# A chained linear-attention and mixture kernel: half-by-half interleaving of the attention slot, identity fills by one full-array matmul, and a subtraction moved from GpSimd onto TensorE

## The diff under test

The list of steps is rewritten: the two halves of a step (`both`) are taken apart, and other work stands between them; several `rec`, `pre` and `moe` steps move. The identity matmul that opens a PSUM accumulation in `first` and in every `z` step was four quadrant matmuls (32x32 weights, 256 columns, fp16) and becomes one with the 128x128 identity. In `au`, GpSimd's R <- R - U0 is dropped (with its semaphore); instead TensorE adds U0 to the PSUM bank through a float32 identity matmul of 384 columns ahead of the eight A U0 matmuls, which now accumulate, and VectorE's subtraction from R stays as it was.

```diff
--- before.py
+++ after.py
@@ -189,7 +189,6 @@
         u0_rdy = sem("u0_rdy")
         u0_done = sem("u0_done")
         au_rdy = sem("au_rdy")
-        ru_done = sem("ru_done")
         r2_done = sem("r2_done")
         u2_rdy = sem("u2_rdy")
         u_done = sem("u_done")
@@ -211,71 +210,81 @@
                 if has_next:
                     pre(step, w + 1, 1 - p, which)
 
-            def both(step):
-                for hf in range(2):
-                    lev(step, w, p, hf)
-
-            def up(f):
-                for part in range(2):
-                    moe("up", m, f, part)
-
-            def down(t, *fs):
-                for f in fs:
-                    moe("down", m, t, f)
-
             pre("value", w, p, None)
             n("square")
-            both("first")
+            lev("first", w, p, 0)
             r("u0", 0)
+            lev("first", w, p, 1)
             r("u0", 1)
             moe("weigh", m - 1, 1)
-            up(0)
-            both("y0")
+            lev("y0", w, p, 0)
+            moe("up", m, 0, 0)
             n("norm")
-            moe("low", m, 0)
-            up(1)
+            lev("y0", w, p, 1)
+            moe("up", m, 0, 1)
+            lev("z0", w, p, 0)
+            r("au", 0)
             n("unit", 0)
             n("unit", 1)
-            both("z0")
+            lev("z0", w, p, 1)
+            moe("low", m, 0)
+            moe("up", m, 1, 0)
+            moe("up", m, 1, 1)
+            lev("y1", w, p, 0)
+            r("au", 1)
+            lev("y1", w, p, 1)
             moe("low", m, 1)
-            r("au", 0)
-            both("y1")
-            up(2)
-            both("z1")
+            moe("up", m, 2, 0)
+            lev("z1", w, p, 0)
+            moe("up", m, 2, 1)
+            n("turn", 0)
+            lev("z1", w, p, 1)
+            n("turn", 1)
             moe("low", m, 2)
-            r("au", 1)
-            both("y2")
-            n("turn", 0)
-            n("turn", 1)
-            up(3)
-            both("z2")
+            lev("y2", w, p, 0)
+            r("u2", 0)
+            lev("y2", w, p, 1)
+            r("u2", 1)
+            lev("z2", w, p, 0)
+            n("product", 0)
+            lev("z2", w, p, 1)
+            moe("up", m, 3, 0)
+            moe("up", m, 3, 1)
+            lev("y3", w, p, 0)
+            r("y", 0)
+            lev("y3", w, p, 1)
             moe("low", m, 3)
-            r("u2", 0)
-            n("product", 0)
-            both("y3")
-            r("u2", 1)
-            down(0, 0, 1)
-            both("z3")
-            both("quads")
-            r("y", 0)
-            both("m32y")
             n("product", 1)
+            lev("z3", w, p, 0)
             r("y", 1)
-            both("m32z")
+            lev("z3", w, p, 1)
+            lev("quads", w, p, 0)
+            moe("down", m, 0, 0)
+            moe("down", m, 0, 1)
+            lev("m32y", w, p, 0)
             pre("product_q", w, p, 0)
+            lev("m32y", w, p, 1)
+            lev("quads", w, p, 1)
+            moe("down", m, 0, 2)
             r("s", 0)
-            down(0, 2, 3)
-            both("m64y")
+            lev("m32z", w, p, 0)
+            moe("down", m, 0, 3)
+            r("s", 1)
+            lev("m32z", w, p, 1)
             pre("product_q", w, p, 1)
             moe("weigh", m, 0)
-            r("s", 1)
-            down(1, 0, 1)
+            lev("m64y", w, p, 0)
             rec("z", w, p, 0)
-            both("m64z")
+            moe("down", m, 1, 0)
+            lev("m64y", w, p, 1)
             n("turn_q", 0)
+            moe("down", m, 1, 1)
+            lev("m64z", w, p, 0)
             rec("z", w, p, 1)
+            moe("down", m, 1, 2)
+            lev("m64z", w, p, 1)
             n("turn_q", 1)
-            down(1, 2, 3)
+            moe("down", m, 1, 3)
 
         def run(lev, rec, pre, moe):
             for step, which in (("square", None), ("norm", None), ("unit", 0), ("unit", 1),
@@ -489,16 +498,10 @@
                         nc.gpsimd.tensor_tensor(kn64[w % 3][:, half(which), 0:D], k_raw[p][:, half(which), :], unit,
                                                 ALU.mult).then_inc(ku_done, 1)
 
-                def rec(step, w, p, o):
-                    if step == "u0":
-                        pool.wait_ge(u0_done, 2 * w + o + 1)
-                        nc.gpsimd.tensor_tensor(R[o][:, :, :], R[o][:, :, :], U0[o][:, :, :],
-                                                ALU.subtract).then_inc(ru_done, 1)
-
                 def none(*_):
                     return
 
-                run(lev, rec, pre, none)
+                run(lev, none, pre, none)
 
             @block.scalar
             def _(act):
@@ -622,7 +625,6 @@
                                                 ALU.subtract).then_inc(r_done, 1)
                     if step == "au":
                         dve.wait_ge(au_rdy, 2 * w + o + 1)
-                        dve.wait_ge(ru_done, 2 * w + o + 1)
                         nc.vector.tensor_tensor(R2[o][:, :, :], R[o][:, :, :], thin(rbank[o]),
                                                 ALU.subtract).then_inc(r2_done, 1)
                     if step == "u2":
@@ -725,9 +727,7 @@
                         past(pe, (fx_done, ft_done)[hf], w)
                         past(pe, my_done, 4 * (w - 1) + 2 + hf + 1)
                         pe.wait_ge(ah_done, 2 * w + hf + 1)
-                        for b in range(NB):
-                            rows = quarter(b)
-                            mm(yb[rows, :, :], small_eye[rows, 0:BLK], small_eye[rows, :], start=True, stop=True)
+                        mm(xybank[hf][:, HH * BLK:2 * HH * BLK], eye, small_eye, start=True, stop=True)
                         for h in heads:
                             for b in range(NB):
                                 rows, tile = quarter(b), Ah[p][quarter(b), HH * hf + h, quarter(b)]
@@ -750,9 +750,8 @@
                         n = int(step[1])
                         pe.wait_ge(xt_done, 10 * w + 2 * n + hf + 1)
                         pe.wait_ge(yc_done, 8 * w + 2 * n + hf + 1)
-                        for b in range(NB):
-                            rows = quarter(b)
-                            mm(xb[rows, :, :], small_eye[rows, 0:BLK], XX[hf][rows, 0, :, :], start=True, stop=True)
+                        mm(xybank[hf][:, 0:HH * BLK], eye, XX[hf][:, 0, :, :].rearrange("p h c -> p (h c)"),
+                           start=True, stop=True)
                         for h in heads:
                             for b in range(NB):
                                 rows = quarter(b)
@@ -817,9 +816,10 @@
                         last.then_inc(u0_rdy, 1)
                     if step == "au":
                         pe.wait_ge(u0_done, 2 * w + o + 1)
+                        mm(out[:, 0:HH * D], ident[:, :], U0[o][:, :, :].rearrange("p h d -> p (h d)"), start=True, stop=True)
                         for h in range(HH):
                             last = mm(thin(out)[:, h, :], A32[p][:, HH * o + h, :], U0[o][:, h, :],
-                                      start=True, stop=True)
+                                      start=False, stop=True, skip_group_check=True)
                         last.then_inc(au_rdy, 1)
                     if step == "u2":
                         pe.wait_ge(r2_done, 2 * w + o + 1)
```

## The program it belongs to

```python
for t in range(S):                      # attention, per head
    y[:, :, t] = einsum('bhd,bhde->bhe', q[:, :, t], state)
    v_old = einsum('bhde,bhd->bhe', state, kt)          # kt: normalised key
    state = state + bt * einsum('bhd,bhe->bhde', kt, vt - v_old)
...
for e in range(E):                      # experts
    out += p[:, e:e+1] * (maximum(x @ w1[e], 0) @ w2[e])
...
gate = 1 / (1 + exp(-(x @ w_gate)))     # gated block
return (gate * (x @ w_val)) @ w_out
```

## Where the time went without the edit

| | before |
|---|---|
| median of 3 runs | 1794.69 us (1793.51 to 1794.86) |
| profiled execution, time | 1794.86 us |
| profiled execution, span | 1793.1 us |
| mean granted TensorE clock | 0.973 |
| TensorE matmul busy | 1692.4 us (94%), 18166 instructions |
| VectorE / ScalarE / GpSimd busy | 654.3 / 444.9 / 168.8 us |

### Its profile

How to read it: one execution, slowest core, us unless ns; L and a number is a source line. 1 busy time by engine, 2 the same in 40 slices (tenths; PEclk the granted TensorE clock), 3 DMA queues, 4 the chain that set the end, 5 groups by cost and what they waited for, 6 DMA issues and landing times. The chain is left out here.

```text
span 1793.1 us, 41745 instructions
## 1 busy us (share of the span) xinstructions
PE 1692.4 (94%) x18166; PEld 1520.0 (85%) x18166; DVE 654.3 (36%) x1265; ACT 444.9 (25%) x852; POOL 168.8 (9%) x213
## 2 busy tenths in 40 slices
PE   3889999999999599999999999999989999999999
PEld 2678888888888489999999999999978888888888
DVE  2566666766664123222222222222234222222222
ACT  2333333433332121121112111111124222222222
POOL 2411111111111030030000300000000000000000
PEclk9899999989999799999999999999999999999999
DMA  8143333333211552311221211211012000000000
GB/s 150 33 112 85 85 85 85 86 85 85 65 47 46 178 207 91 141 36 36 70 106 36 71 35 35 97 36 37 34 53 80 18 1 18 10 8 18 0 18 18
DMA packets 171757, 113.68 MB, mean 63 GB/s; under 512 B 82224, under 2 KB 151216, under 8 KB 171600
## 3 DMA queue, kind: packets, MB, share of 16 engines
q1 hardware_dynamic: 171600, 111.33, 22.0%
HBM read 92.44 MB, written 18.87 MB: 62 GB/s over the span
## 5 line engine op out<-in xcount | busy, mean ns | idle before, releaser
L1124 DVE SCALAR_TENSOR_TENSOR hl<-ebank,hh 128x512 fp32r<-128x512 f32 x168 | 116.4, 693 | 504.3 <-ACT hh L1089 504.3
L1089 ACT ACTIVATE hh<-ebank 128x512 fp32r<-128x512 f32 x168 | 100.7, 599 | 580.8 <-PE ebank L1153 580.8
L1151 PE MATMUL ebank<-w2l,hh 128*128 128x384 f32 x672 | 226.2, 337 | 2.7 <-DVE hl L1124 2.7
L1153 PE MATMUL ebank<-w2h,hh 128*128 128x384 f32 x672 | 226.3, 337 | 0.0
L1152 PE MATMUL ebank<-w2h,hl 128*128 128x384 f32 x672 | 225.5, 336 | 0.0
L1151 PE MATMUL ebank<-xl,w1h 128*128 128x512 f32 x504 | 197.0, 391 | 9.4 <-DMA xl<-x_lo 9.4
L1153 PE MATMUL ebank<-xh,w1h 128*128 128x512 f32 x504 | 199.7, 396 | 0.0
L1152 PE MATMUL ebank<-xh,w1l 128*128 128x512 f32 x504 | 199.4, 396 | 0.0
L1151 PEld LDWEIGHTS ebank<-w2l,hh 128*128 128x128 f32 x672 | 126.2, 188 | 9.7 <-DVE hl L1124 3.2
L1152 PEld LDWEIGHTS ebank<-w2h,hl 128*128 128x128 f32 x672 | 126.2, 188 | 6.0
L1153 PEld LDWEIGHTS ebank<-w2h,hh 128*128 128x128 f32 x672 | 126.0, 188 | 0.0
(11 more groups left out here) (158 smaller groups left out, 2925.4 us busy)
## 6 DMA issues: line engine op xcount, KB each, us to landing
xh<-x_hi SPq DMA_DIRECT2D x24, 768.0 KB, 4.4
xl<-x_lo SPq DMA_DIRECT2D x24, 768.0 KB, 6.0
brep<-in_beta SPq DMA_DIRECT2D x24, 256.0 KB, 5.5
k_raw<-in_k SPq DMA_DIRECT2D x12, 384.0 KB, 4.9
v_raw<-in_v SPq DMA_DIRECT2D x12, 384.0 KB, 3.7
q<-in_q SPq DMA_DIRECT2D x12, 384.0 KB, 5.2
x_hi<-yhi SPq DMA_DIRECT2D x48, 96.0 KB, 2.1
x_lo<-ylo SPq DMA_DIRECT2D x48, 96.0 KB, 2.2
```

Source lines behind the costliest of these rows:

```text
L1089: nc.scalar.activation(hs[i][0][:, :], bank[i][:, :], ACT.Relu).then_inc(hh_done, 1)
L1124: nc.vector.scalar_tensor_tensor(out=hs[i][1][:, :], in0=bank[i][:, :], scalar=0.0, in1=hs[i][0][:, :].bitcast(F32), op0=ALU.max, op1=ALU. ...
L1151: mm(dst, stat[0], mov[1], start=first, stop=False)
L1153: return mm(dst, stat[0], mov[0], start=False, stop=last)
```

## Timing with the edit

The edit cost 1.1% of the run time.

| | before | after |
|---|---|---|
| median | 1794.27 us (1793.51 to 1794.86) | 1811.72 us (1809.28 to 1820.42) |
| ratio | | 1.0108, 95% interval 1.0082 to 1.0134 |
| profiled execution: time / span | 1794.86 / 1793.1 us | 1813.87 / 1812.1 us |
| mean granted TensorE clock | 0.973 | 0.972 |
| TensorE busy, instructions | 1692.4 us, 18166 | 1732.2 us, 17854 |

The account below looks back on a forecast made before the run. The prediction took TensorE to set the pace in attention's 12 slots of about 42 us. It summed 14 (identity) + 19 (splits) - 14 (VectorE waits) = +19 us and predicted 1813 us, range 1797 to 1830.

Parts of the forecast that it names:

- an identity matmul: In each half of the au step on TensorE: 384 float32 columns, estimated 0.6 us each, 24 of them, +14 us.
- pairs of small-tile steps taken apart: In attention: thirteen pairs get full-array work between them; at 0.12 us a split, 1.6 us a slot, +19 us.
- waits that go away: TensorE's waits on VectorE, 0.44 and 0.76 us before two products: 1.2 us a slot, 12 slots, -14 us.
- TensorE sets the pace of attention: Attention, 240 to 360 us: TensorE busy 114.25 of 120 us; dropping GpSimd's subtraction gives nothing.
- One 128x128 fill for four quadrant ones: 256 columns: four quadrant matmuls take 0.11 to 0.12 us together, a full one 0.12; nothing won.
- The idle time without a releaser: Unexplained 0.60 us of TensorE idle in the slot sampled; not in the sum, goes only in the faster case.
- case for a faster kernel: Small-tile entry and exit hidden, identity costs one pass' worth, 0.60 us idle goes: about 1783 us; faster 0.15.

## Afterwards

### Why the prediction was right, and which of its terms were not

The prediction added +14 us for an identity matmul, +19 for pairs of small-tile steps taken apart and -14 for waits that go away, and said 1813 us; the kernel took 1811.72 (before: 1794.27). The main cause of the slowdown is work that the change adds to an engine with almost no idle time: at the same mean clock of 0.96 TensorE was busy 41.83 us in a slot before and 44.57 in a slot after, 2.7 us more, some 33 us over 12 slots. Two parts add it, and together they make 2.6 of the 2.7: the taking apart of the small-tile pairs (1.5 us a slot) and the float32 identity matmuls (1.1). Idle time that went away, 17.4 us of the 440 from 120 to 560 us (26.2 to 8.8), paid for about half.

1. **TensorE sets the pace of attention.** Right. It was busy 413.8 of those 440 us before and 431.2 after, and in neither was there a wait of TensorE on GpSimd, so the 23.7 us less of GpSimd work (168.8 to 145.1) had nothing to shorten. No run takes that work away by itself.

2. **The identity matmul: forecast 0.6 us each, 24 of them, +14 us.** Right in the sum. It takes 0.75 us, but the eight matmuls behind it fall from 1.91 to 1.72, net 0.56 us or 13.4 in all. With this part alone a slot at clock 0.96, which has two of them, was busy 1.03 us longer than before. That kernel took 1.0048 times as long as the one before (1.0017 to 1.0079), 3 to 14 us, but it also had 7.6 us less idle time without a visible cause from 120 to 560 us and a higher clock there (0.97 against 0.93), so its time is a weaker proof than the slot.

3. **Thirteen pairs taken apart: forecast 0.12 us each, 1.6 a slot, +19 us.** About right. An interruption of wide float32r matmuls measures 0.19 us in the timeline. With the pairs joined again and nothing else moved, a slot of the same 1004 matmul records at the same clock took 44.26 us instead of 45.46, 1.20 less with its waits, 14 us over 12 slots, and 1.5 less in busy time, which is 0.12 for each pair. It is the largest single term that can be undone. The kernel itself took 1.0034 instead of 1.0108 times the time of before, 13 us less, but that this equals the 14 is partly chance: its mean clock was also higher (0.979 against 0.972), an estimated 10 us, and longer waits on VectorE and 3.4 us of idle time that came back offset that. The Trainium skill, page "TensorEngine Tiling (Array Packing)", section Key Properties, says that changing the tiling mode drains TensorE; the 0.21 us into the small tiles, where wide matmuls follow each other at 0.12, agrees.

4. **One 128x128 fill for four quadrant ones: forecast nothing.** Right: with this part alone the kernel took 0.9995 times as long (0.9971 to 1.0019). The four quadrant matmuls took 0.12 us together, as long as one wide matmul of 256 columns, so three instructions fewer are no time less.

5. **The waits on VectorE: forecast -14 us, because the new order puts other work ahead of both.** Wrong, and the step that failed. They fell by 2.9 us between 120 and 560 us (11.5 to 8.6). The wait for the masked query product moved from the second query product to the query transposes, 0.76 us to 0.62 in two single slots. The prediction asked whether other work now stood before the old waiting place, and not who would meet that semaphore next.

6. **The idle time without a releaser: left as it was in the forecast, 0.60 us in the slot sampled.** Wrong as well, and to the other side, so that it hid the miss of point 5; the prediction named the 0.60 us only in its case for a faster kernel. One slot stood for twelve; over 440 us these gaps were 14.5 us, up to 4.2 at once, and after the change there are none. In one profiled execution of each kernel they were 7 us with either the au part or the fills alone, 2.0 with the new order alone, 0.7 with the order and the au part, 2.3 with the order and the fills, and 3.4 with the pairs joined. The order of steps, then, seems to remove most of them, but how much they vary by themselves was not measured, and no run isolates what they are. The sum kept its size because 2.9 + 14.5 us of idle went where 14 were forecast.

7. **The clock was not in the forecast.** The first slot shows it: 39.55 to 75.61 us before and 39.67 to 82.39 after, 6.7 us longer; the granted clock is 0.50 from 68 to 84 us after, and 0.93 or more there before. Part of that is the clock of that one execution: the kernel with the au part alone issues the same matmuls as before in this slot and took 39.88 us there at a mean clock of 0.74, against 36.06 at 0.91 before, 3.8 us more. How much of the 6.7 us is the clock (0.83 in the slot after) was not measured apart; the other kernels with the new order took 39.2 to 42.1 us. The ten slots behind it differ by 12.9 us together (448.4 to 461.3) and the rest of attention by -1.1; with 0.1 at the start that is the whole +18.6. Beyond this slot the clock of the whole change is no worse than before (0.95 and 0.93 from 120 to 560 us). But that is so only because the parts meet. The new order alone took 1853.41 us, 1.0375 times the time of before, at a mean clock of 0.83 in that stretch; with the identity matmul of au put in for GpSimd's subtraction it took 1812.66 us, ratio 1.0085, at 0.93. The prediction had nothing that could foresee this; that the clock could be left out of its sum was luck. The parts alone would sum to +4.2%, and the whole is +1.1%.

The two terms that the change adds were forecast rightly. That the sum was right too is luck: two misses of opposite sign, the waits and the idle time without a releaser, nearly cancelled.

### What to carry to other kernels

When one engine is full, work put between the steps of a group has to be paid on that engine: before interleaving, look in the timeline at what it costs to leave and enter the group, and multiply by the number of seams. Count idle time over the whole stretch and by cause, not in one slot, and for each wait ask which instruction meets the same semaphore next. Parts of a change cannot be judged one by one where they set the clock: here the new order was 3.75% slower alone, and the identity matmul, a cost by itself, took most of that back.

### What the runs showed of the hardware

- TensorE's granted clock can stand at half while the engine has no idle time. With the new order of steps alone, from 382 to 394 us (8 to 20 us into a slot), the clock is 0.50 with TensorE busy 12.0 of 12 us. With the new order and the identity matmul in au, a stretch that holds the same steps, here 3 to 15 us into a slot, runs at 1.00 and just as full:

```profile
224.00:228.00 4.00, 4.00 (x120) 3.37 (x120) 3.26 (x11) 1.36 (x4) 1.29 (x2) 1.00 0.53 124
228.00:232.00 4.00, 4.00 (x92) 3.48 (x91) 1.73 (x4) 0.77 (x2) 0.33 (x1) 1.00 0.78 168
232.00:236.00 4.00, 4.00 (x95) 3.74 (x95) 1.52 (x4) 0.48 (x2) 0.00 (x0) 1.00 0.04 8
```

  The only difference in code is that float32 identity matmul and the GpSimd subtraction it replaces. The Trainium skill, page "TensorE: Matmul & The Clock Gate", section "Part 1: The HAM clock gate", says that the gate follows how busy TensorE has been; the busy share of this profile does not tell the two kernels apart, so it can't be used to foresee the clock. Which property of the matmuls decides was not tried. It is also not the same in every slot: of the ten slots behind the first, seven had a mean clock of 0.77 to 0.80 with the new order alone and three 0.89 to 0.96, and the kernel before had one of 48.69 us at 0.82 among nine at 0.93 to 1.00.
- Half the clock was not quite twice the time here: a slot with a mean clock of 0.80 took 51.22 us (50.23 busy) and one with 0.96 took 45.60 (43.44 busy). By these means the first spent about 17 us more at half clock, worked out as twice the missing share of the span; had all work gone half as fast there, it would have cost 8.5 us, and the busy time grew by 6.8.
- A float32 matmul of 384 columns, two records, took 0.75 us from its start to the next group's, and one of 128 columns 0.27; a float32r matmul of 384 columns, one record, took 0.17 to 0.18.
